# One loop of wide tiles per expert, with the turning back moved to the first four products

**Trace summary.** One profiled execution on the slowest core, in us unless ns is written; L12 is line 12 of the kernel. 1 busy time (PEld: TensorE's weight loads), 2 busy tenths in 40 slices (PEclk: granted clock), 3 DMA queues, 4 the chain that ended last, 5 costly groups with the idle time before them and its releaser, 6 DMA issues.

```text
span 963.5 us, 15920 instructions
## 1 busy us (share of the span) xinstructions
PE 838.0 (87%) x4810; PEld 758.2 (79%) x4811; DVE 557.4 (58%) x998; ACT 373.6 (39%) x625; POOL 401.1 (42%) x294
## 2 busy tenths in 40 slices
PE   3899999999984479999898898969687999999991
PEld 3788988888874479989898898969275788888871
DVE  4899999999976443435444353523057644445540
ACT  2778787878873003121111222110341334333003
POOL 2010111101222736454433445332525989895204
PEclk9999999999997689999999999979787999999996
DMA  6577658666896566354434445313677878784118
GB/s 149 132 204 224 169 146 237 187 146 184 234 338 221 197 205 195 124 160 144 156 111 156 147 133 163 135 60 95 184 255 245 263 223 262 231 259 159 44 33 273
DMA packets 100646, 172.96 MB, mean 180 GB/s; under 512 B 35632, under 2 KB 37680, under 8 KB 100592
## 3 DMA queue, kind: packets, MB, share of 16 engines
q1 hardware_dynamic: 65520, 80.17, 28.2%
q10 hardware_dynamic: 28672, 71.05, 23.4%
q0 software_dynamic: 6400, 20.98, 6.6%
HBM read 98.18 MB, written 54.53 MB: 158 GB/s over the span
## 4 chain that ended last, share of the span: by engine, by line
PE 75%; DVE 8%; issue 6%; another core or an unknown queue 4%; DMA 2%; ACT 2%; POOLq 1%; POOL 1%; DVEq 0%; SPq 0%; ACTq 0%
PE bank L1457 7%; PE bank L1716 5%; PE bank L1717 5%; PE bank L1718 5%; PE bank L1731 4%; PE bank L1732 4%; PE bank L1730 4%; PE bank L1627 3%; PE bank L1629 3%; PE bank L1628 3%; PE bank L1468 3%; PE bank L1469 3%; PE bank L1445 3%; PE bank L1647 3%
## 5 line engine op out<-in xcount | busy, mean ns | idle before, releaser
L638 POOL TENSOR_TENSOR wring<-stage,wring 128x1024 fp32r<-128x1024 f32 (+1 forms) x116 | 274.2, 2395 | 183.8 <-ACT wring L846 164.7
L846 ACT ACTIVATE wring<-stage 128x1024 fp32r<-128x1024 f32 (+1 forms) x116 | 121.1, 1060 | 376.4 <-PE bank L1718 90.8
L1716 PE MATMUL bank<-wring 128*128 128x400 f32 x256 | 95.3, 372 | 34.9 <-issue 30.4
L993 DVE TENSOR_TENSOR wring<-bank,wring 128x768 fp32r<-128x768 f32 x96 | 91.9, 957 | 12.4 <-ACT wring L764 10.3
L764 ACT ACTIVATE wring<-bank 128x384 fp32r<-128x384 f32 x192 | 84.2, 494 | 38.0 <-PE bank L1457 37.8
L754 ACT ACTIVATE work<-bank,stat 128x768 f32<-128x768 f32 x96 | 95.6, 995 | 7.7 <-DVE stat L987 6.4
L624 POOL TENSOR_TENSOR rinv<-rsum,least_sum 128x6 f32<-128x6 f32 x16 | 3.1, 196 | 226.5 <-ACT work L754 226.5
L984 DVE TENSOR_REDUCE stat<-bank 128x1 f32<-128x768 f32 x96 | 91.4, 952 | 7.0 <-PE bank L1446 5.0
L1344 DVE TENSOR_SCALAR wring<-bank 128x400 fp32r<-128x400 f32 x64 | 36.8, 574 | 100.8 <-PE bank L1718 88.3
L1718 PE MATMUL bank<-wring 128*128 128x400 f32 x256 | 91.9, 359 | 1.6 <-issue 1.6
L1717 PE MATMUL bank<-hT_hl,wring 128*128 128x400 f32 x256 | 92.2, 360 | 0.0
(11 more groups left out here) (218 smaller groups left out, 1770.5 us busy)
## 6 DMA issues: line engine op xcount, KB each, us to landing
stage<-in_moe_w_dram ACTq DMA_DIRECT2D x128, 512.0 KB
wring<-wring SPq DMA_DIRECT2D x92, 192.0 KB
ys<-work SPq DMA_DIRECT2D x40, 256.0 KB
work<-xs SPq DMA_DIRECT2D x8, 768.0 KB, 4.6
xs<-stage SPq DMA_DIRECT2D x7, 768.0 KB, 4.4
ys<-stage SPq DMA_DIRECT2D x7, 768.0 KB, 5.8
xs<-stage SPq DMA_DIRECT2D x7, 512.0 KB, 6.5
ys<-stage SPq DMA_DIRECT2D x7, 512.0 KB, 6.6
```

The source lines that it names most:

```text
L638: nc.gpsimd.tensor_tensor(wring[:, bass.ds(at + DC * F, GW)], stage[:, at_stage(g, j), :], wring[:, bass.ds(at, GW)].bitcast(F32), ALU.sub ...
L846: nc.scalar.activation(wring[:, bass.ds(high_at(m, e, j), GW)], stage[:, j % STAGES, :], ACT.Copy).then_inc(w_high, 1)
L1716: mm(to, high, wide_x[0][:, c], start=c == 0, stop=False)
```

**Starting point.**

| what | value |
|---|---|
| median of three runs | 964.29 us (962.91 to 968.61) |
| the profiled execution | 965.23 us, span 963.5 us |
| TensorE matmul busy | 838.0 us, 87% of the span |
| VectorE busy | 557.4 us, 58% |
| ScalarE busy | 373.6 us, 39% |
| GpSimd busy | 401.1 us, 42% |
| mean granted TensorE clock | 0.945 of full speed |
| wide tiles | from about 336 us to 697 us of the span |

**Computes.**

```python
x = attn_out.transpose(0, 2, 1, 3).reshape(1536, 512)
# mixture 1: D = 512, E = 8, F = 1024, two experts a token
top2 = np.argpartition(-noisy_logits, 2, axis=1)[:, :2]
for e in range(E):
    for k in range(2):
        mask = top2[:, k] == e
        h = np.maximum(x[mask] @ w1[e], 0.0)
        out[mask] += top2_w[mask, k, None] * (h @ w2[e])
# mixture 2: the same layers with one expert a token
```

**Modification.** TensorE's program for the experts 0 to 6 is now one loop an expert, `Fori(begin, final + 1)`, with no written-out first tile and no conditions around it; the loop tests at its end. The number of the following expert's last tile is read between the second and the third product of the second layer, where before all eight, and one more, were read ahead of the first tile. The last expert has one condition. Every tile now turns results back, the first too, where what it turns is not used: so several semaphores start NB or DC higher. The turning back stands behind the products 0, 1, 2 and 3 of the first layer instead of 1, 3, 5 and 6. The next tile's rows are turned in two pairs, one after the third product of the second layer and one in the middle of the fourth, instead of after each product, and VectorE's order in `step` follows. The wait for the table is now behind the first `turn_x` instead of behind the fourth.

```diff
--- before.py
+++ after.py
@@ -344,7 +344,7 @@
         out_st = sem("out_st")
 
         LOADS = 6
-        BACK_AT = (1, 3, 5, 6)
+        BACK_AT = (0, 1, 2, 3)
         assert len(BACK_AT) == NB == DC
 
         def head_rows(t, h):
@@ -513,7 +513,7 @@
             def wide_store(t):
                 row = wide_start(t)
                 for b, n in enumerate(BLOCKS):
-                    sp.wait_ge(wide_yrow, t * NB + (b + 2))
+                    sp.wait_ge(wide_yrow, t * NB + (NB + b + 2))
                     sp.sem_inc(rows_seen, 1)
                     if not (isinstance(t, int) and t == 0 and b == 0):
                         sp.wait_ge(y_st, t * (16 * NB) + 16 * b)
@@ -689,7 +689,7 @@
                 for t in range(TT):
                     if t == KEPT_LOW:
                         turned = pool.value_load(last_upto[0:1, E - 1:E], min_val=E - 1, max_val=NT[0] - 1)
-                        pool.wait_ge(wide_backed, turned * NB)
+                        pool.wait_ge(wide_backed, turned * NB + NB)
                         pool.sem_inc(y_seen, 1)
                     fetch_one(rows_of(t), 0, 0, t, y_low)
 
@@ -1352,8 +1352,9 @@
                     if d == 0 and at_start(t):
                         dve.wait_ge(xs_put, 16 * TT * TOPK[0])
                         dve.wait_ge(x_st, 16 * B)
+                        dve.wait_ge(wide_backed, NB)
                     elif d == 0:
-                        dve.wait_ge(wide_backed, t * NB)
+                        dve.wait_ge(wide_backed, t * NB + NB)
                     vec.tensor_copy(wide_yT[:, d], wide_down[d % 2][:, 0:WIDE]).then_inc(wide_yT_rdy, 1)
 
                 def y_rows(t, b, from_ps, done, count):
@@ -1365,18 +1366,16 @@
                     vec.tensor_copy(wide_y[b % 2][0:n], from_ps[0:n]).then_inc(wide_yrow, 1)
 
                 def step(t, before):
-                    for d in range(DC):
-                        if d == DC - 1:
-                            x_split(t, d)
-                            y_out(before, d)
-                        else:
-                            y_out(before, d)
-                            x_split(t, d)
+                    for d in range(DC - 1):
+                        y_out(before, d)
+                    for b in range(NB):
+                        x_split(t, b)
+                    y_out(before, DC - 1)
                     for f in range(FC):
                         h_split(t, f)
                         if f in BACK_AT:
                             b = BACK_AT.index(f)
-                            y_rows(before, b, wide_back, wide_backed, before * NB + (b + 1))
+                            y_rows(before, b, wide_back, wide_backed, before * NB + (NB + b + 1))
 
                 later_rows(0)
                 tables(0)
@@ -1487,7 +1486,8 @@
 
             pe.sem_inc(mm1_done, 1)
             pe.sem_inc(mm2_done, 1)
-            pe.sem_inc(wide_yrow, 1)
+            pe.sem_inc(wide_yrow, NB + 1)
+            pe.sem_inc(wide_yT_rdy, DC)
             pe.wait_ge(pool_c, 9)
             for u in range(2):
                 prep_unit(0, 0, u)
@@ -1721,7 +1721,7 @@
                 def down(t, d, at):
 
                     if d >= 2:
-                        pe.wait_ge(wide_yT_rdy, t * DC + (d - 1))
+                        pe.wait_ge(wide_yT_rdy, t * DC + (DC + d - 1))
                     to = wide_down[d % 2][:, 0:WIDE]
                     for f in range(FC):
                         if d == 0:
@@ -1730,6 +1730,9 @@
                         mm(to, high, wide_h[0][:, f], start=f == 0, stop=False)
                         mm(to, high, wide_h[1][:, f], start=False, stop=False)
                         ins = mm(to, low, wide_h[0][:, f], start=False, stop=f == FC - 1)
+                        if d == DC - 1 and f == FC // 2 - 1:
+                            for b in range(2, NB):
+                                turn_x(t + 1, b)
                     ins.then_inc(wide_downed, 1)
 
                 def turn_y(t, b):
@@ -1745,7 +1748,7 @@
                 def down_rows(t, b, at):
 
                     if b >= 2:
-                        pe.wait_ge(wide_yrow, t * NB + b)
+                        pe.wait_ge(wide_yrow, t * NB + (NB + b))
                     n = BLOCKS[b]
                     to = wide_down[b % 2][0:n]
                     for f in range(FC):
@@ -1757,51 +1760,47 @@
                                      stop=f == FC - 1 and i == 1)
                     ins.then_inc(last_down, 1)
 
-                def up_all(t, e, before):
+                def up_all(t, e):
                     pe.wait_ge(w_low, e * GRAN + GRAN // 2)
                     for f in range(FC):
                         up(t, f, 2 * e % 3 * HALF_W)
-                        if f in BACK_AT and not at_start(t):
-                            turn_y(before, BACK_AT.index(f))
-
-                def tile(t, e, before):
-                    up_all(t, e, before)
-                    pe.wait_ge(w_low, e * GRAN + GRAN)
-                    for d in range(DC):
-                        down(t, d, (2 * e + 1) % 3 * HALF_W)
-                        if d < DC - 1:
-                            turn_x(t + 1, d)
-                        if d == DC - 2:
-                            turn_x(t + 1, d + 1)
+                        if f in BACK_AT:
+                            turn_y(t, BACK_AT.index(f))
+
+                def down_all(t, e, d):
+                    if d == 0:
+                        pe.wait_ge(w_low, e * GRAN + GRAN)
+                    down(t, d, (2 * e + 1) % 3 * HALF_W)
 
                 for b in range(NB):
                     turn_x(0, b)
                     if b == 0:
                         keep_busy(20, wide_down[0][:, 0:P])
-                pe.wait_ge(rt_tab, 1)
-                finals = [last_tile(e) for e in range(E)]
-                before_final = pe.value_load(but_last[0:1, 0:1], min_val=E - 2, max_val=NT[0] - 2)
+                        pe.wait_ge(rt_tab, 1)
+                        final = last_tile(0)
+                begin = 0
                 for e in range(E - 1):
-                    final = finals[e]
-                    if e == 0:
-                        tile(0, 0, None)
-                        with pe.If(final > 0):
-                            with pe.Fori(0, WIDE_MAX - 1) as i:
-                                with pe.If(final > i):
-                                    tile(i + 1, 0, i)
-                    else:
-                        before = finals[e - 1]
-                        tile(before + 1, e, before)
-                        with pe.If(final > before + 1):
-                            with pe.Fori(1, WIDE_MAX) as i:
-                                with pe.If(final > before + i):
-                                    tile(before + 1 + i, e, before + i)
-                final, before = finals[E - 1], finals[E - 2]
-                with pe.If(final > before + 1):
-                    with pe.Fori(0, WIDE_MAX - 1) as i:
-                        with pe.If(before_final > before + i):
-                            tile(before + 1 + i, E - 1, before + i)
-                up_all(final, E - 1, before_final)
+                    with pe.Fori(begin, final + 1) as t:
+                        up_all(t, e)
+                        down_all(t, e, 0)
+                        down_all(t, e, 1)
+                        following = last_tile(e + 1)
+                        if e == E - 2:
+                            before_final = pe.value_load(but_last[0:1, 0:1], min_val=E - 2, max_val=NT[0] - 2)
+                        down_all(t, e, 2)
+                        turn_x(t + 1, 0)
+                        turn_x(t + 1, 1)
+                        down_all(t, e, 3)
+                    begin, final = final + 1, following
+                with pe.If(before_final >= begin):
+                    with pe.Fori(begin, before_final + 1) as t:
+                        up_all(t, E - 1)
+                        for d in range(DC):
+                            down_all(t, E - 1, d)
+                            if d == DC - 2:
+                                turn_x(t + 1, 0)
+                                turn_x(t + 1, 1)
+                up_all(final, E - 1)
                 pe.wait_ge(w_low, E * GRAN)
                 for b in range(NB):
                     down_rows(final, b, (2 * E - 1) % 3 * HALF_W)
```

**Effect.** Change in run time: -3.1%.

The changed kernel takes 934.95 us (median of 10 runs, 929.12 to 939.06) against 964.03 us for the kernel before, measured beside it (median of 10 runs). The ratio is 0.9691, with a 95% interval of 0.9659 to 0.9723: about 3.1% faster.

What follows compares the result with a forecast made beforehand. The prediction took TensorE to bound the wide tiles. From 964.3 us it took 20 for holes, added 2 for reads and 3 for store stalls, and took 4 at the last tile: about 945 us, range 936 to 957 us.

Steps and rivals of the forecast that it cites:

- holes that go: Tile boundaries where TensorE jumps over an unused loop: seven holes of 22.4 us, read as the jump's price; about 20 us off.
- numbers read inside the tiles: A number read inside each tile, at an estimated 0.3 us, costing 2 us in all.
- stalls on stores: Turning back behind four neighbouring products leaves stores less time: up to 1 us a tile, 3 us in all likeliest.
- the end of the last tile: Last tile: rows stored some 7 us sooner, gathers start sooner, the 18.19 us hole before VectorE's copy shrinks about 4 us.
- costs set against the gain: Inside the tiles: 2 us for reading numbers and 3 us for stalls from stores with less time.
- one remaining jump: The jump over the last expert's condition, left in the changed kernel at about 2.5 us.
- The price of a read: One number read inside a tile: estimated at 0.3 us.
- The first tile: The longest hole, 8.0 us, stands before it; other work is awaited there too, so it was left out.
- The unused turning: First tile's turning back of unused results: claimed to fall mostly into a stall already there; no size given.

**Why the prediction was right in direction and too small.**

The forecast was 945 us, with 936 to 957 us as the range: 964.3 us, less 20 us for holes that go, plus 2 us for numbers read inside the tiles, plus 3 us for stalls on stores, less 4 us at the end of the last tile. Measured were 935 us. Two steps failed. The 5 us of costs set against the gain did not exist, and what the holes cost behind them, at TensorE's lower clock, was put at nothing and was worth another 5 us. The holes and their cause came as forecast, and the end of the last tile near it.

The main cause of the outcome is the one forecast. TensorE's old program jumped over an unused loop, with a whole tile in its body, between two experts, and stood still at each of the seven boundaries, 22.4 us in all; the new one runs straight on and has 2.4 us of such holes left. With jumps over a whole unused tile put back into the changed kernel it takes 952.5 us instead of 935 us, and the holes are back; with the same conditions around four transposes it takes 931.9 us and has none between the middle tiles. So the code jumped over decides whether there is a hole, and neither the condition nor the branch does. The six middle holes that came back sum to 10.2 us, though, against 14.9 us in the kernel before: what sets their size is not shown. With only the loops changed, and every turning in its old place, the kernel takes 935.5 us (ratio 0.972, 0.967 to 0.977), against a ratio of 0.969 (0.966 to 0.972) for the whole change.

The instruction queue bears this out: 39 packets before the change, 26 after it, 38 with the large jumps put back, 26 with the small ones, and 26 or 27 in the four other kernels measured, which like the changed one jump over a whole tile only before the last one. The Trainium skill says on the page "Runtime: NRT & Kernel Launch", section "Instruction fetch mechanics", that code is fetched ahead only in sequence, in blocks of 16 KiB, and that a taken branch out of the fetched window waits for the fetch. By that rule a jump inside the window is free and one beyond it is not; the traces agree, with 0.64 MB in 39 packets (16.4 KB each) and with the two jump experiments. That it is this fetch is inferred from the packets; the runs show directly only that a whole tile jumped over makes a hole, in every place but one, and four transposes between middle tiles do not.

Point by point:

1. The holes: forecast at -20 us (22.4 us, less one remaining jump). Measured -20.0 us: 22.38 us before, and 1.24 us before the last tile and 1.12 us inside its first layer after. Right.
2. The clock: not in the sum, and the first step that failed. The forecast priced a hole at its own length alone. Behind three of the seven holes (before tiles 2, 7 and 8) the old kernel ran at the 1.2 GHz level for some us. Tile 2 took 42.66 us against 41.2 to 41.3 us for those with full clock, 1.4 us; tile 7, without the hole behind it, 40.30 us against 38.77 us, 1.5 us; tile 8's first layer 21.60 us against 19.53 us (20.65 less its 1.12 us hole), 2.1 us. Together 5.0 us, gone with the holes: in the five kernels without middle holes the granted clock stays full from tile 2 to the last but one. It also fell behind two of the holes with the large jumps put back, of 2.78 and 7.63 us, but behind none of the other five there, of 1.2 to 1.8 us; and behind two of the seven holes of 2.5 to 3.2 us with eight more reads a tile.
3. The costs set against the gain, 2 us for reads inside the tiles and 3 us for stalls on the store buffers: both measured at nothing. This is the second step that failed, and it is worth 5 us. The middle tiles take 38.6 us each and TensorE has no wait of over 0.3 us in them. The price of a read, an estimate for which the forecast gave no row, was about right (eight more cost 0.35 us each), but the only one in a tile is covered by matmuls handed over before. And VectorE did wait 4.3 us in six on stores in the whole wide part, but TensorE never on VectorE for it, and with the turning back in its late places the middle tiles were no shorter (38.59 us). A wait of an engine with slack was priced as if it were TensorE's.
4. The end of the last tile: forecast -4 us. Measured -5.4 us up to the last copied rows, of which 1.8 us were given back until the end in the profiled execution, with the routing at a granted clock of 0.61 instead of 0.85: net -3.6 us. With the turning back in its late places again the stretch took 34.4 us instead of 28.7 us, and the kernel 941.1 us, so the mechanism (earlier stores, earlier gathers, a shorter hole of VectorE) holds. Three remarks on it. The net comes so near the forecast by luck: from the last copied rows to the end it took 267.8 and 268.5 us in the two kernels with 23.9 us of lower clock there, and 265.2 to 267.0 us in the six others, so the 1.8 us seem to be the clock's; the clock also has a part, not separated, in the 5.4 us, since the last product's 24 matmuls took 7.7 us from first to last start in the kernel before, mostly at the lower clock, and 5.3 us in the changed one; and VectorE does not wait for the gathers but for TensorE's signal, as the last section tells.
5. The first tile: left out of the sum, rightly. TensorE began it 3.3 us earlier, but tile 2's first matmul, less the 2.56 us hole before it in the old kernel, came only 0.7 us earlier. VectorE's first split of a product, which stands on the path, came 1.0 us earlier (348.58 us instead of 349.54 us). With all nine numbers read ahead again the tile began 6.5 us later and the kernel took 936.6 us, not told apart from 935 us. The unused turning was hidden there as forecast.

The account: -20.0 (holes), -5.0 (clock), -3.6 (end), and some -1.5 in the first tile and in small differences of the middle ones give the 30.1 us between the two profiled executions. Of the 10 us between 945 and 935 us, 5 us are the costs that did not exist and 5 us the clock; the small terms left over cancel against the difference between the median and the profiled execution.

**What to carry to other kernels.**

Where an engine that bounds the kernel waits for "issue" at the same place of every round, look at what its program jumps over there: lay out the usual case so that it runs straight through, and keep what is jumped over small. Price such a hole with the clock that it may cost behind it, read from the granted clock after each hole. Price a wait or a register read only if the engine that has it lacks slack: one read behind queued matmuls was free, nine in a row made a 2.5 us hole. Where a wait falls together with GpSimd's indirect DMAs, look at when the signal came, and not only at when the work behind it was handed over.

**What the hardware showed that was not expected.**

- A jump over a tile's code cost 1.2 to 2.8 us, not a constant: 2.4 to 2.6 us in the kernel before, 1.2 to 1.8 us in five of six places with the large jumps put back, 1.1 to 1.4 us before the last tile in four kernels that keep only the last expert's jump there, and nothing visible at that place with the loops alone, although the jump is the same in the source. Where code comes to lie seems to matter; this was not tried. Two such jumps in a row cost 7.5 and 7.6 us, more than twice one.
- A compare and branch left no mark. The Trainium skill gives about 108 ns for it ("Advanced Engine Details and Errata", section "Control Flow Timing"). The run with seven small conditions agrees in so far as its tiles stayed at 38.60 us; the 108 ns themselves no run here can show.
- TensorE's signal that a product is done comes late while GpSimd issues indirect DMAs, and that is what VectorE stands still for. Its hole in the last tile is 17.58 us in the kernel before and 11.75 us in the changed one, put down to "remote" by the profile, but the semaphore that ends it is the one that TensorE raises behind each product of the second layer. In the kernel before, the second product's last matmul starts at 674.33 us and the signal comes at 688.50 us; in the changed one the first product's last matmul starts at 642.23 us and the signal comes at 649.93 us. Elsewhere it comes 0.4 us behind that start. In all eight kernels measured the late signal comes 2.5 to 3.1 us behind the end of the last gather of the first series. The same holds at the first tile: there TensorE's first signal comes 3.7 to 3.8 us behind GpSimd's last indirect DMA in all eight, at 348.6 to 349.6 us, although the last matmul of the product started 6.4 to 13.3 us before. That explains why VectorE starts at nearly the same time there whatever TensorE does, and why earlier gathers shorten the last tile. It is read from these times: no run took the indirect DMAs away, and how they would delay the signal is left open.
